# Linear attention and two feed-forward layers: scores moved behind outputs, seven products in a row

## The edit

In the middle blocks attention is visited in pairs 2, 4, 5 and 6 alone. A visited pair runs its seven products in a row, then the down step that stood between products 6 and 5, then `second(c)` and directly behind it `scores(c + 1)`, then the other down step. The scores go to `hb` (the products' banks) once the pair's joins are done; the next pair's products 1 and 7 wait for the masking that empties them. The first scores of the middle blocks stand alone, behind product 4 of the first pair. Where the next pair is visited, its predecessor makes its second gate (tile 2p + 1) at its own end, not at the next pair's start; odd tiles have a gate buffer of their own. `q` has two buffers for the later chunks, and loads are issued in another order.

```diff
+VISITS = {2: 0, 4: 1, 5: 2, 6: 3}
+def visit(blk, p):
+    c = (blk + 1) * B + VISITS[p] if p in VISITS else None
+    following = c + 1 if p in VISITS else 2 * B if (blk, p) == (SEVEN[0], 0) else CHUNKS
+    return c, following if following < CHUNKS else None
+def gate_early(p):
+    return p + 1 in VISITS
...
-            return hb if c < B and c % 2 else ab
+            return hb if c < B and c % 2 or c >= 2 * B else ab
...
-                    if more:
-                        load_sum(q + 1, 0)
-                        load_sum(q + 1, 1)
...
+                    if q + 1 < LAST_Q:
+                        for n in (1, 2, 3, 0):
+                            load_sum(q + 1, n)
+                    c, following = visit(blk, p)
+                    if c is not None and c + 1 < CHUNKS:
+                        load_values(c + 1)
+                    if following is not None and following + 1 < CHUNKS:
+                        load_kT(following + 1)
+                        load_q(following + 1)
...
+                if masked is not None:
+                    pe.wait_ge(sem["probs"], 2 * masked + 1)
                 have("b11")
                 product(1, block_of(first, 0), "b11")
...
+                if masked is not None:
+                    pe.wait_ge(sem["probs"], 2 * masked + 2)
                 have("t3")
                 product(7, sums(0), "t3")
                 have("t2")
                 product(6, sums(1), "t2")
-                attention(blk + 1, 4 * p)
-                if q:
+                if q and c is None:
                     down(*divmod(blk * FT1 + 2 * p - 2, FT1))
-                attention(blk + 1, 4 * p + 1)
                 pe.wait_ge(sem["part1"], q + 1)
                 pe.wait_ge(sem["taken1"], 7 * q + 1)
                 have("t1")
                 product(5, sums(2), "t1")
...
-                product(4, block_of(second, 1), "t4")
-                attention(blk + 1, 4 * p + 2)
+                product(4, block_of(second_piece, 1), "t4")
+                if c is not None:
+                    down(*divmod(blk * FT1 + 2 * p - 2, FT1))
+                    second(c)
+                if following is not None:
+                    pe.wait_ge(sem["taken1"], 7 * q + 7)
+                    scores(following)
                 down(*divmod(blk * FT1 + 2 * p - 1, FT1))
-                attention(blk + 1, 4 * p + 3)
...
             def high(blk, f):
                 wait(act, sem["gmax"], blk * FT1 + f + 1)
-                copy(g[0][:, f % 2, :], gate[:, f % 2, :]).then_inc(sem["g_hi"], 1)
+                if f % 2:
+                    wait(act, sem["g_used"], blk * FT1 + f - 1)
+                copy(g[0][:, f % 2, :], gate(f)).then_inc(sem["g_hi"], 1)
...
+                if q and gate_early(p - 1):
+                    high(*divmod(blk * FT1 + f - 1, FT1))
                 if q:
                     copy_first(q)
+                if q and not gate_early(p - 1):
                     square(*divmod(blk * FT1 + f - 1, FT1))
...
                 square(blk, f)
+                if gate_early(p) and p in VISITS:
+                    square(blk, f + 1)
                 high(blk, f)
+                if gate_early(p) and p not in VISITS:
+                    square(blk, f + 1)
...
-                dve.wait_ge(sem["taken1"], 7 * q + 5)
-                clamp(blk, f)
+                if c is None:
+                    dve.wait_ge(sem["taken1"], 7 * q + 5)
+                    clamp(blk, f)
                 join(q, 4, h[:, 1, LEFT_T], part7, 3)
                 dve.wait_ge(sem["taken1"], 7 * q + 6)
                 tt(part7, of_product(5), part7, ALU.add).then_inc(sem["taken1"], 1)
+                if c is not None:
+                    dve.wait_ge(sem["taken1"], 7 * q + 5)
+                    clamp(blk, f)
+                    if gate_early(p):
+                        dve.wait_ge(sem["taken1"], 7 * q + 7)
+                        clamp(blk, f + 1)
...
                 larger(blk, f)
...
-                attention(blk + 1, 4 * p + 2)
-                attention(blk + 1, 4 * p + 3)
+                if gate_early(p):
+                    if c is None:
+                        dve.wait_ge(sem["taken1"], 7 * q + 7)
+                        clamp(blk, f + 1)
+                    larger(blk, f + 1)
+                if c is not None:
+                    take_outputs(c)
+                if following is not None:
+                    mask_scores(following)
+                if c is not None:
+                    add_update(c)
```

More of the change, by code:

```diff
@@ L173, in place @@
     plain("scratch", [P, 1])
-    plain("warm", [P, BLK // 2])
     for name in STATISTICS:
@@ L203, in place @@
     plain("w_pair", [P, 2, 512])
+    plain(f"q{B + 1}", [P, PAIRS, P])
+    plain("gate_odd", [P, BLK])
+    mem["warm"] = put("warm", [P, BLK // 2], at=cursor[0])
     plain("h", [P, 2, BLK])
@@ L249, in first_phase @@
 def first_phase(nc, block, io, sem, mem, x2_dram, s_dram, finish):
-    w, w_raw, x, y, g, gate = (mem[n] for n in ("w", "w_raw", "x", "y", "g", "g_raw"))
+    w, w_raw, x, y, g = (mem[n] for n in ("w", "w_raw", "x", "y", "g"))
     tables, state, half_bias = (mem[n] for n in ("tables", "state", "half_bias"))
@@ L274, in of, with gate @@
     def of(name, c):
-        return mem[f"{name}{set_of(c)}"]
+        return mem[f"{name}{B + c % 2 if name == 'q' and c >= B else set_of(c)}"]
+    def gate(f):
+        return mem["gate_odd"][:, :] if f % 2 else mem["g_raw"][:, 0, :]
     with ExitStack() as ctx:
@@ L334, in load_kT, with load_q, load_values @@
                 load("kT", c)
-            def load_rest(c):
+            def load_q(c):
+                if c > B + 1:
+                    sp.wait_ge(sem["y_ready"], c - 1)
+                load("q", c)
+            def load_values(c):
                 if c > B:
                     sp.wait_ge(sem["y_ready"], c)
-                load("q", c)
-                if c > B:
                     sp.wait_ge(sem["ku_ready"], min(c, UPDATES))
@@ L344, in load_rest @@
                     load("kn", c)
+            def load_rest(c):
+                load_q(c)
+                load_values(c)
             def load_pair(i):
@@ L432, in _ @@
                     q = pair_number(blk, p)
-                    more = q + 1 < LAST_Q
-                    first = (blk + 1) * B
                     if blk == SEVEN[0] and 1 <= p <= FPAIRS - AHEAD:
@@ L486, in _, with outputs_taken @@
             mm = nc.tensor.matmul
+            def outputs_taken(c):
+                wait(pe, sem["y_done"], c - B)
+                pe.wait_ge(sem["state_added"], min(c, UPDATES))
             def scores(c):
@@ L493, in scores @@
                     wait(pe, sem["probs"], 2 * c - 2)
-                else:
-                    wait(pe, sem["y_done"], c - B)
-                    pe.wait_ge(sem["state_added"], min(c, UPDATES))
+                elif c < 2 * B:
+                    outputs_taken(c)
                 if c < B:
@@ L556, in second @@
             def second(c):
+                if c >= 2 * B:
+                    outputs_taken(c)
                 outputs(c)
@@ L580, in pair @@
                 q = pair_number(blk, p)
-                first, second = w[2 * p], w[2 * p + 1]
+                first, second_piece = w[2 * p], w[2 * p + 1]
                 def have(name):
@@ L592, in sums @@
                     return lambda part_, k: s[0][:, n, part_, k * P:(k + 1) * P]
+                c, following = visit(blk, p)
+                masked = visit(blk, p - 1)[1]
                 if q:
@@ L784, in square @@
                 wait(act, sem["clamped"], blk * FT1 + f + 1)
-                nc.scalar.activation(gate[:, f % 2, :], gate[:, f % 2, :], ACT.Square,
+                nc.scalar.activation(gate(f), gate(f), ACT.Square,
                                      bias=half_bias[:, 0:1], scale=0.5).then_inc(sem["squared"], 1)
@@ L995, in clamp @@
                     wait(dve, sem["h_ready"], h_count(blk, f))
-                wait(dve, sem["g_used"], n - 1)
-                nc.vector.tensor_scalar(gate[:, f % 2, :], gelu_in(blk, f), 1.0, -1.0, ALU.min, ALU.max)\
+                wait(dve, sem["g_lo" if f % 2 else "g_used"], n - 1)
+                nc.vector.tensor_scalar(gate(f), gelu_in(blk, f), 1.0, -1.0, ALU.min, ALU.max)\
                     .then_inc(sem["clamped"], 1)
@@ L1001, in larger @@
                 wait(dve, sem["squared"], blk * FT1 + f + 1)
-                tt(gate[:, f % 2, :], gelu_in(blk, f), gate[:, f % 2, :], ALU.max).then_inc(sem["gmax"], 1)
+                tt(gate(f), gelu_in(blk, f), gate(f), ALU.max).then_inc(sem["gmax"], 1)
             def join(q, p, out, other, have):
@@ L1029, in pair @@
                 if q:
-                    larger(*divmod(blk * FT1 + f - 1, FT1))
+                    if not gate_early(p - 1):
+                        larger(*divmod(blk * FT1 + f - 1, FT1))
                     dve.wait_ge(sem["gmax"], blk * FT1 + f)
                 join(q, 7, part7, part, 2)
```

(13 more changed lines are left out.)

## The program it belongs to

```python
# attention with a decaying state: 4 batches, 8 heads, 768 positions, 64 dims
for t in range(S):
    state = gamma * state + einsum('bhd,bhe->bhde', k[:, :, t], v[:, :, t])
    y[:, :, t] = scale * einsum('bhd,bhde->bhe', q[:, :, t], state)
x = y as (3072 tokens, 512)
# first feed-forward layer, w_in 512x2048, w_out 2048x512
h = x @ w_in
g = where(h >= 1, h, where(h <= -1, 0, (h + 1) ** 2 / 4))
x = g @ w_out
# second layer: x @ w_in2 (1024), softmax times h, layer norm, @ w_out2
```

## Baseline

| what | value |
|---|---|
| median of 3 runs (lowest, highest) | 843.97 us (843.20, 844.18) |
| profiled execution: its time, its span | 843.57 us, 841.7 us |
| busy: TensorE, weight loads, VectorE, ScalarE, GpSimd | 99%, 85%, 65%, 42%, 35% |
| granted TensorE clock in all 40 slices | 9 (90% of full speed or more) |
| share of products (L575) in the chain that ended last | 19% |
| one product (6 matmuls), one down step (12 matmuls), by starts in the timeline | 0.71 us, 2.75 us |
| `clamp` L997, `larger` L1002, join L1010, mean of all | 0.557, 0.714, 0.422 us |
| `copy_first` (ScalarE, 128x256) and the two `sums_low` (VectorE) in the timeline | 0.39 us, 1.54 us |

### Profiler output for the unedited kernel

One profiled execution on the slowest core, in us unless ns is written; L12 is line 12 of the kernel. 1 busy time (PEld: TensorE's weight loads), 2 busy tenths in 40 slices (PEclk: granted clock), 3 DMA queues, 4 the chain that ended last, 5 costly groups with the idle time before them and its releaser, 6 DMA issues.

```text
span 841.7 us, 15092 instructions
## 1 busy us (share of the span) xinstructions
PE 837.3 (99%) x5876; PEld 714.5 (85%) x5876; DVE 551.0 (65%) x1020; ACT 355.6 (42%) x557; POOL 294.0 (35%) x278
## 2 busy tenths in 40 slices
PE   9999999999999999999999999999999999999998
PEld 8788888898889888888888888888888888888886
DVE  5656567666755576555855563667889898898831
ACT  2444343333322243223422233355566676766632
POOL 2687555445332253225221222246431113211000
PEclk9999999999999999999999999999999999999999
DMA  9934358854444435444444304210175544456351
GB/s 341 386 118 143 129 175 307 273 197 150 153 137 127 151 114 165 161 137 127 131 133 142 111 26 150 100 38 13 50 231 172 176 148 151 162 183 182 112 181 57
DMA packets 75592, 129.21 MB, mean 154 GB/s; under 512 B 7552, under 2 KB 25984, under 8 KB 75520
## 3 DMA queue, kind: packets, MB, share of 16 engines
q1 hardware_dynamic: 74944, 127.71, 46.5%
q10 hardware_dynamic: 576, 0.52, 0.2%
HBM read 94.65 MB, written 33.55 MB: 152 GB/s over the span
## 4 chain that ended last, share of the span: by engine, by line
PE 99%; ACT 0%; DVE 0%; issue 0%
PE acc L671 32%; PE h L575 19%; PE o_ps L1482 16%; PE p L1374 14%; PE h L641 10%; PE att L508 2%; PE att L520 2%; PE att L534 1%; PE att L552 1%; PE acc L692 1%; PE att L544 1%; PE acc L520 0%; PE h L658 0%; PE att L500 0%; PE h L500 0%; ACT o L1501 0%
## 5 line engine op out<-in xcount | busy, mean ns | idle before, releaser
L671 PE MATMUL acc<-g_hi,w 128*128 128x512 f32 x768 | 258.8, 398 | 0.0
L1147 POOL TENSOR_TENSOR g_lo<-g_raw,g_hi 128x512 fp32r<-128x512 f32 x96 | 130.6, 1360 | 309.6 <-ACT g_hi L715 309.6
L671 PEld LDWEIGHTS acc<-g_hi,w 128*128 128x128 f32 x768 | 144.1, 188 | 34.6 <-issue 3.4
L785 ACT ACTIVATE g_raw<-g_raw,half_bias 128x512 f32<-128x512 f32 x96 | 69.3, 722 | 230.7 <-DVE g_raw L997 230.7
L1010 DVE TENSOR_TENSOR h<-h 128x256 f32<-128x256 f32 x192 | 81.1, 422 | 106.0 <-PE h L575 76.5
L671 PE MATMUL acc<-g_lo,w 128*128 128x512 f32 x384 | 149.8, 390 | 0.0
L715 ACT ACTIVATE g_hi<-g_raw 128x512 fp32r<-128x512 f32 x96 | 60.7, 633 | 86.8 <-DVE g_raw L1002 86.7
L575 PE MATMUL h<-x_hi,s 128*128 128x256 f32 x512 | 93.8, 281 | 0.0
L997 DVE TENSOR_SCALAR g_raw<-h 128x512 f32<-128x512 f32 x96 | 53.5, 557 | 57.1 <-PE acc L671 55.7
L1002 DVE TENSOR_TENSOR g_raw<-h,g_raw 128x512 f32<-128x512 f32 x96 | 68.6, 714 | 24.0 <-ACT g_raw L785 23.9
L575 PEld LDWEIGHTS h<-x_hi,s 128*128 128x128 f32 x512 | 81.1, 189 | 2.5
(11 more groups left out here) (144 smaller groups left out, 1489.8 us busy)
## 6 DMA issues: line engine op xcount, KB each, us to landing
s<-w_sums SPq DMA_DIRECT2D x128, 256.0 KB, 2.8
z<-zq SPq DMA_DIRECT2D x24, 512.0 KB, 2.8
zt<-z SPq DMA_DIRECT2D x92, 128.0 KB, 3.0
kT<-in_kT SPq DMA_DIRECT2D x24, 256.0 KB, 3.3
q<-in_q SPq DMA_DIRECT2D x24, 256.0 KB, 2.8
v<-in_v SPq DMA_DIRECT2D x24, 256.0 KB, 3.5
w_sums<-s_made SPq DMA_DIRECT2D x6, 1024.0 KB, 5.1
x2T<-y SPq DMA_DIRECT2D x24, 256.0 KB, 2.7
```

Of the source, the lines that this page charges most:

```text
L671: last = mm(acc[m][:, :], ww, gg[:, f % 2, :], start=f == 0 and t == 0, stop=f == FT1 - 1 and t == 2)
L785: nc.scalar.activation(gate[:, f % 2, :], gate[:, f % 2, :], ACT.Square, bias=half_bias[:, 0:1], scale=0.5).then_inc(sem["squared"], 1)
L1147: tt(g[1][:, f % 2, :], gate[:, f % 2, :], g[0][:, f % 2, :].bitcast(F32), ALU.subtract)\
```

## Measured

The edit cost 0.65% of the run time.

The changed kernel takes 849.18 us (848.32 to 850.02, 6 runs) against 843.67 us for the kernel before in the same sessions: ratio 1.0065, 95% interval 1.0052 to 1.0078. It is slower by 5.5 us; the forecast was 846.4 us, with 841.5 to 849 us as its range. The profiled execution was the slowest of the six, 850.02 us (span 848.2 us, against 841.7 us before), so its parts add up to a little more than the median.

The account below looks back on a forecast made before the run. TensorE, busy 99% in the four middle blocks, was taken as the bound. Stalls of 5.5 us plus 1.7 us for first scores made 7.2, less 4.6 us of merges: 2.6 us slower, predicted 846.4 us, range 841.5 to 849 us.

Parts of the forecast that it names:

- The forecast's own figure for a kernel in which these stalls vanish: Whole kernel: if ScalarE and VectorE overlap more and all eight stalls vanish, 844 - 4.6 + 1.7 = 841.1 us, faster.
- the first scores: Start of the middle blocks: the very first scores wait for the part7 sum with nothing ahead of them, 1.7 us once.
- 0.5 us of stall six times: Pairs 2 and 4, outside the first middle block: product 5 waits for product 1's copy and join, 0.5 us each.
- The walk: Pairs 2 and 4: square, larger, high, copy and join after ScalarE's `high` end at 273.15; product 5 could start at 272.82.
- 1.25 us twice: First middle block, pairs 2 and 4: product 5 stalls 1.25 us each, as VectorE's weight sums stand in between.
- The two weight sums: First middle block, on VectorE within the chain before product 5: taken to last 1.54 us.
- 0.3 us for each merged entry: Scores directly behind outputs: entering and leaving, 0.3 us, is paid once for both; 15 merges gain about 4.6 us.

## Review

### Why the prediction was wrong in size and right in direction

The main cause of the measured outcome is the seven products in a row, over work that stands ahead of them on other engines. Product 5 of a visited pair writes into product 1's place and so waits for ScalarE's copy of product 1 and VectorE's join of product 2, and these stand behind the pair before's second gate tile, which the change moved ahead of them. With the down step put back between products 6 and 5, and all else of the change kept, the kernel takes 840.86 us instead of 849.18 us, and is about 0.3% faster than the kernel before (843.58 us in that session). With the seven products left in a row and ScalarE's copy alone put ahead of its `high`, it takes 841.54 us. So it takes both, the missing gap and that order, to make the change slow. The forecast's own figure for a kernel in which these stalls vanish, 841.1 us, lies near both times, in part by luck: the gain in it was too small, and neither of the two kernels is free of other losses.

- **Right: where the time would come from and, in the main, where it would be lost.** The forecast said that merged attention stages save entries and exits, that product 5 would wait behind the early gate in pairs 2 and 4, longest in the first middle block, and that the first scores would wait for the last join. All of these are in the trace. Not forecast were two waits in the first middle block: 0.28 us for a load in pair 2, and 0.45 us of product 5 in pair 5. With the copy put first, the waits in blocks 2 to 4 were gone, which shows that its order was in the chain.
- **Mis-sized: the wait in the steady blocks.** "0.5 us of stall six times" was 0.92 to 1.01 us six times: a visited pair takes 13.30 us where product 5 does not wait and 14.22 us where it does (in the last middle block 12.82 us, and 13.81 to 13.83 us), 5.7 us in all and not 3.0 us. The walk took the odd tile's `larger` at 0.69 us, its length in the kernel before. It took 1.28 us, as GpSimd's `low` ran beside it: with `low` held back until `larger` was done, `larger` took 0.69 us and the pair 13.64 us. There product 5 started 0.39 us behind product 6's last matmul instead of 0.12 us, so 0.27 us late, and the walk of the prediction, 273.15 against 272.82 us, gives 0.33 us: the walk held, and the length put into it did not. The Trainium skill, on the page "SBUF — State Buffer" in "Who interferes with whom", says that a VectorE instruction with two SBUF inputs contends with a GpSimd instruction that reads SBUF, and that the order of issue decides which of the two blocks. The trace agrees: `larger` has both inputs in SBUF, started 0.57 us behind `low` and ended 0.55 us behind its end, a little less than the 0.69 us that it takes alone.
- **Mis-sized: the first middle block.** "1.25 us twice", 2.5 us, for which the prediction gave no working, was 1.15, 3.57 and 0.83 us in three pairs, 5.5 us in the profiled execution. That the first of them came so near is luck: part of it is the wait for the load. The two weight sums were taken at 1.54 us; in pair 4 they took 2.78 us, with GpSimd at work beside them throughout, and VectorE had stood idle for 0.58 us until ScalarE had its part of them. The next two took 2.39 us and held pair 5. That GpSimd beside them is what stretches them was seen where `low` was held back: it then ran beside the sums of another pair, and these took 3.34 us instead of 1.28 us. Moving the sums of pair 4 behind a later join cut that wait from 3.26 to 1.75 us, but pair 5 then waited 1.30 us, the granted clock was 0.54 for the 3.7 us behind the shorter wait, and the kernel took 850.71 us.
- **Mis-sized, the other way: the gain.** 0.3 us for each merged entry was 0.41 us for each visited pair: the same outputs and scores that made a pair 13.71 us long make it 13.30 us. For 15 merges that is 6.2 us, not 4.6 us. With the down step put back a visited pair takes 13.35 us, so 0.36 us of the 0.41 us are the merge, and the rest is the seven products in a row. On the page "TensorEngine Tiling (Array Packing)", "Key Properties", the Trainium skill says that changing the tiling mode drains the engine; the trace fits that, with 0.36 us as the price of one way in and out here, but does not show the drain itself.
- **Right: the first scores.** 1.7 us was forecast; 1.62 us idle, or 1.45 us in the pair's length, was measured.

Summed: 1.45 + 5.5 + 5.7 - 6.2 = 6.45 us, against 6.4 us between the two profiles in the middle blocks (the medians lie 5.5 us apart). The forecast had 1.7 + 2.5 + 3.0 - 4.6 = 2.6 us; on 843.97 us that is 846.6 us, and 846.4 us was forecast. The step that failed is the length of VectorE's operations in the new order, the odd tile's `larger` (0.69 us assumed, 1.28 us measured) and the weight sums (1.54 us assumed, up to 2.78 us measured): they were copied from rows in which GpSimd stood idle beside `larger`, and beside the sums worked for their first 0.4 us alone. The trace of the kernel before also has a case in which GpSimd worked beside such sums for 1.1 us, in the first middle block, and there the two took 2.27 us (VectorE, then GpSimd's `low`):

```profile
136.85 2.27 DVE L938 TENSOR_TENSOR s_made<-s_raw,s_made 128x512 fp32r<-128x512 f32 x2 [0.53 <-ACT s_made L715]
```

```profile
136.69 1.29 POOL L1147 TENSOR_TENSOR g_lo<-g_raw,g_hi 128x512 fp32r<-128x512 f32 x1
```

What stays open is why the copy put first saved about 2 us more than the 5.7 us in blocks 2 to 4: its one profile is of an execution in which the clock fell in the first middle block.

### What to carry to other kernels

Putting like stages side by side saves what it costs to enter and leave them, but the stage that stood between two users of a buffer was also the time in which other engines emptied it: before moving it, walk the chain that has to fit into the gap that is left, across all engines, and include the work that the same change moves ahead of it. Take no operation's length from rows in which its neighbours stood elsewhere; look for what will run beside it in the new order. Where the order of two instructions on an engine off the path decides the chain, put the one that the bottleneck waits for first.

### What was not expected of the hardware

A wait can cost more than itself. With ScalarE's copy of product 1 put ahead of its `high`, TensorE was idle for 3.26 us in pair 4 of the first middle block of the profiled execution (window, length, busy, granted clock, DMA share, GB/s):

```profile
164.80:168.20 3.40, 0.17 (x2) 0.87 0.40 154
168.20:174.20 6.00, 5.97 (x23) 0.51 0.92 298
```

From 168.2 to 174.2 us the granted clock is 0.51, which is the lower level of 1.2 GHz, and its product matmuls start every 0.21 us instead of every 0.12 us: pair 4 took 19.53 us instead of 16.87 us. With the weight sums moved, an idle time of 1.75 us was followed by a granted clock of 0.54 for 3.7 us. In the change as it is, a wait of the same 3.26 us had no such effect:

```profile
165.40:168.80 3.40, 0.17 (x2) 1.00 0.50 154
168.80:175.00 6.20, 6.17 (x62) 1.00 0.93 301
```

With GpSimd's `low` held back, 3.40 us of idle time left the clock at 1.00 too. The ten executions with the copy put first fit: the seven with a mean granted clock of 1.0 took 840.96 to 842.49 us, the three with 0.996 to 0.998 took 843.35 to 845.64 us. What decides whether a wait of this length costs the clock no run here shows.
